# Reordering only the first 2,048 of 3,072 tokens, with GpSimd's lists and gathers spread over six passes

**Profile.** The page is one execution under the profiler, slowest core; times in us unless marked ns, Lnnn a source line. Parts: engine busy times, 40 slices in busy tenths (PEclk is TensorE's granted clock), DMA queues, the critical chain, the costliest instruction groups (busy, mean ns, idle before and its releaser), DMA issues.

```text
span 723.2 us, 13110 instructions
## 1 busy us (share of the span) xinstructions
PE 664.2 (92%) x4868; PEld 557.2 (77%) x4869; DVE 465.2 (64%) x816; ACT 321.0 (44%) x502; POOL 198.3 (27%) x222
## 2 busy tenths in 40 slices
PE   5999956998879999959999999989999999999995
PEld 4778834997769999848788888868888887888883
DVE  4778868565546666628798886158888616877500
ACT  3445414454435555526455645144554523545210
POOL 7312213757644544740610002600000220000021
PEclk9999987999979999979999999999999999999998
DMA  8999936764726655640531111511111111110011
GB/s 302 411 343 326 361 130 220 229 207 131 235 91 216 227 202 201 227 143 1 185 114 59 58 59 45 160 59 59 58 59 48 55 59 44 59 59 29 1 73 44
DMA packets 31846, 101.05 MB, mean 140 GB/s; under 512 B 6380, under 2 KB 6524, under 8 KB 31680
## 3 DMA queue, kind: packets, MB, share of 16 engines
q1 hardware_dynamic: 24096, 82.93, 33.2%
q0 software_dynamic: 7712, 17.61, 7.0%
HBM read 87.12 MB, written 16.80 MB: 144 GB/s over the span
## 4 chain that ended last, share of the span: by engine, by line
PE 48%; POOL 4%; issue 3%; DVE 1%; DMA 1%; ACT 1%; POOLq 0%; DVEq 0%; ACTq 0%
PE ps_c L1468 8%; PE ps_c L1469 7%; PE ps_c L1470 7%; PE ps_b L1470 4%; PE ps_b L1469 4%; PE ps_b L1468 4%; POOL f_in L637 2%; PE ps_f L1470 2%; PE ps_f L1469 2%; PE ps_f L1468 2%; PE ps_a L1469 2%; PE ps_a L1470 2%; PE ps_a L1468 2%; PE ps_a L1508 1%; DMA f_in<-x_dram,order 1%
## 5 line engine op out<-in xcount | busy, mean ns | idle before, releaser
L1105 DVE TENSOR_TENSOR w_lo<-raw,w_hi 128x1024 fp32r<-128x1024 f32 x64 | 80.1, 1262 | 60.3 <-ACT w_hi L732 60.3
L673 POOL DMA_INDIRECT out<-f_out,order x24 | 25.7, 1072 | 315.0 <-ACT f_out L691 313.1
L732 ACT ACTIVATE w_hi<-raw 128x1024 fp32r<-128x1024 f32 x64 | 67.8, 1059 | 74.7 <-PE ps_y L1470 62.2
L1468 PE MATMUL ps_c<-c_hi,u_lo 128*128 128x512 f32 x216 | 85.6, 396 | 5.3 <-ACT f_p L691 3.5
L1128 DVE TENSOR_TENSOR u_lo<-u_f,u_hi 128x1792 fp32r<-128x1792 f32 x27 | 54.7, 2024 | 53.3 <-ACT u_hi L722 50.6
L1469 PE MATMUL ps_c<-c_lo,u_hi 128*128 128x512 f32 x216 | 84.3, 390 | 0.0
L1470 PE MATMUL ps_c<-c_hi,u_hi 128*128 128x512 f32 x216 | 84.2, 390 | 0.0
L1468 PE MATMUL ps_h<-x_hi,w_lo 128*128 128x256 f32 x256 | 72.3, 283 | 1.6 <-DVE w_lo L1105 1.3
L1470 PE MATMUL ps_h<-x_hi,w_hi 128*128 128x256 f32 x256 | 72.4, 283 | 0.0
L1469 PE MATMUL ps_h<-x_lo,w_hi 128*128 128x256 f32 x256 | 72.4, 283 | 0.0
L691 ACT ACTIVATE f_u<-ps_c 128x512 f32<-128x512 f32 x58 | 34.7, 598 | 70.3 <-PE ps_c L1470 68.0
(11 more groups left out here) (213 smaller groups left out, 1533.6 us busy)
## 6 DMA issues: line engine op xcount, KB each, us to landing
raw<-wpack SPq DMA_DIRECT2D x64, 512.0 KB, 4.0
u_f<-wunit SPq DMA_DIRECT2D x27, 512.0 KB, 3.3
v_sb<-vW SPq DMA_DIRECT2D x32, 390.0 KB, 5.7
k_sb<-kT SPq DMA_DIRECT2D x32, 250.0 KB, 5.2
q_sb<-qT SPq DMA_DIRECT2D x16, 384.0 KB, 6.0
x_dram<-x_buf SPq DMA_DIRECT2D x4, 1536.0 KB, 11.7
o_f<-wout SPq DMA_DIRECT2D x1, 1536.0 KB, 6.3
order_dram<-token,place POOLq DMA_INDIRECT x24
```

The source lines that it names most:

```text
L673: pool.indirect_dma_start(out=out[:, :], out_offset=bass.IndirectOffsetOnAxis(ap=order[:, n:n + 1], axis=0), in_=f_out[:, t % OUTS, :], in ...
L732: act.activation(w_hi[c % RING][:, :], raw[:, c % RAW, :], ACT.Copy).then_inc(s_whi, 1)
L1105: dve.tensor_tensor(w_lo[c % RING][:, :], raw[:, c % RAW, :], w_hi[c % RING][:, :].bitcast(F32), ALU.subtract).then_inc(s_wlo, 1)
L1468: pe.matmul(out_, a_lo, b_hi, start=first, stop=False, skip_group_check=goes_on)
```

**Timings so far.**

- time, median of 3 runs: 727.25 us (725.46 to 728.51)
- the profiled execution: its time, its span: 725.01 us, 723.2 us
- TensorE matmul busy: 664.2 us (92%)
- VectorE, ScalarE, GpSimd busy: 465.2, 321.0, 198.3 us
- granted TensorE clock, mean: 0.967
- list writes, 24: 26.8 us, mean 1.115 us
- row gathers for the dense layer, 24: 30.5 us, mean 1.271 us
- output writes, 24: 25.7 us, mean 1.072 us

**Reference program.**

```python
# attention: 4 batches x 8 heads x 768 tokens x 64; window of 32 + 24 keys and 8 memory keys
do_compute = x @ w_skip > 0
xc = x[do_compute]
e_idx = np.argmax(xc @ w_gate, axis=1)                 # 8 experts, 512 -> 1024 -> 512
h = np.maximum(xc[mask] @ w1[e], 0.0)                  # mask = (e_idx == e)
y[mask] = gate_w[mask, None] * (h @ w2[e])
out[do_compute] = xc + y
# then, for all 3,072 tokens:
h = np.maximum(np.maximum(x @ w1, x @ w2), x @ w3)     # 512 -> 768
return h @ w_out
```

**Modification.** Only the first 2,048 tokens (16 tiles of 128, `LT`) are put in an order with the skipped ones first; the third group is tokens 2,048 to 3,071 in their own order. It is loaded by one plain transfer and stored by eight plain transfers, both issued by SyncE. There are 16 list writes instead of 24: five before the write-back of pass 0 and three behind it, four before that of pass 1 and four behind it. The first group's eight gathers are issued two in each of the four passes ahead of the last, each pair with a wait for its landing ahead of the pass's write-back. `SPARE` goes from 2 to 5 and `MINT` from 5 to 8: `rest` is the number of passes less five, and if fewer than 1,024 of the first 2,048 tokens are skipped, five passes are added instead of two. Index blocks per expert tile number 38 instead of 42.

```diff
-MINT = 5
-SPARE = 2
-TILES = NT // TOK + E - 1 + SPARE
-NBLK = TB * TILES
+MINT = 8
+SPARE = 5
+EXPERT_TILES = NT // TOK + E - 1
+TILES = EXPERT_TILES + SPARE
+NBLK = TB * EXPERT_TILES
+LT = 2 * TG
+LISTED = LT * P
...
             for g in range(NG):
+                if g == 1:
+
+                    sp.wait_ge(s_ftr, 4)
+                    sp.dma_start(f_in[:, :, :], x_dram[LISTED:NT, :].rearrange("(t p) c -> p t c", p=P))\
+                        .then_inc(s_frest, 16)
...
+            for t in range(TG):
+                sp.wait_ge(s_out, LT + t + 1)
+                sp.dma_start(out[LISTED + t * P:LISTED + (t + 1) * P, :], f_out[:, t % OUTS, :])\
+                    .then_inc(s_olast[t % OUTS], 16)
...
-            def put_rows(i, more):
+            def put_rows(i, more, meanwhile=None):
...
+                if meanwhile is not None:
+                    meanwhile()
                 pool.wait_ge(s_scat, i * (16 * TB) + 16 * TB)
                 pool.sem_inc(s_landed, 1)
...
-            list_tokens(0, NTT // 2)
-            put_rows(0, True)
+            list_tokens(0, 5)
+            put_rows(0, True, lambda: list_tokens(5, 8))
             take_rows(1)
             next_rows(1)
-            list_tokens(NTT // 2, NTT)
-            put_rows(1, True)
-            pool.wait_ge(s_listed, 16 * NTT)
+            list_tokens(8, 12)
+            put_rows(1, True, lambda: list_tokens(12, LT))
+            pool.wait_ge(s_listed, 16 * LT)
             pool.dma_start(order[:, :], order_dram.rearrange("(p t) o -> p (t o)", p=P)).then_inc(s_order, 16)
...
-            i = rest
-            take_rows(i)
-            next_rows(i)
-            pool.wait_ge(s_order, 16)
-            load_rows(0, s_fin)
-            pool.wait_ge(s_fin, 16 * TG)
-            put_rows(i, True)
-            i = rest + 1
+            for j in range(SPARE - 1):
+                i = rest + j
+                take_rows(i)
+                next_rows(i)
+                if j == 0:
+                    pool.wait_ge(s_order, 16)
+                load_rows(0, 2 * j, 2 * j + 2)
+                pool.wait_ge(s_fin, 32 * j + 32)
+                put_rows(i, True)
+            i = rest + SPARE - 1
             take_rows(i)
             put_rows(i, False)
...
             pool.wait_ge(s_ftr, 2)
-            load_rows(1, s_fin)
-            for g in range(NG):
+            load_rows(1, 0, TG)
+            for g in range(2):
                 for t in range(TG):
-                    if t == TG // 2 and g + 2 < NG:
-                        pool.wait_ge(s_ftr, 2 * g + 4)
-                        load_rows(g + 2, s_fin)
                     store_rows(g, t)
...
-            step(dve.tensor_scalar(spare[:, :], total[0:1, E:E1], float(GT), float(SPARE), ALU.is_lt, ALU.mult),
+            step(dve.tensor_reduce(skipped[:, :], ps_cnt[:, 0:LT, E], AX.X, ALU.add), wait=False)
...
+            step(dve.tensor_scalar(spare[:, :], skipped[0:1, :], float(GT), float(SPARE), ALU.is_lt, ALU.mult),
```

More of the change, by code:

```diff
@@ L119, in build @@
         ident = sb("ident", [P, P])
-        idx = sb("idx", [P, NBLK], I32)
-        gidx = sb("gidx", [P, NBLK], I32)
+        idx = sb("idx", [P, TB * TILES], I32)
+        gidx = sb("gidx", [P, TB * TILES], I32)
         table = sb("table", [1, 32], I32)
@@ L138, in build @@
         idx_q = sb("idx_q", [P, TB], I32)
[L140 to L143, removed]
+        token = sb("token", [P, LT], I32)
+        token_f = sb("token_f", [P, LT])
+        place = sb("place", [P, LT], I32)
+        order = sb("order", [P, LT], I32)
         gate = sb("gate", [P, NTT])
@@ L198, in build @@
             texp = sb("texp", [1, TILES])
+            skipped = sb("skipped", [P, 1])
             spare = sb("spare", [1, 1])
             tcount = sb("tcount", [1, 1])
[L201 to L206, removed]
+            behind_skip = sb("behind_skip", [P, LT])
+            ahead = sb("ahead", [P, LT])
+            moved = sb("moved", [P, LT])
+            place_n = sb("place_n", [P, LT], I32)
+            place_blk = sb("place_blk", [P, LT], I32)
+            place_row = sb("place_row", [P, LT], I32)
             slot = sb("slot", [P, NTT, E])
@@ L359, in build @@
         s_fin = sem("s_fin")
+        s_frest = sem("s_frest")
+        s_olast = [sem(f"s_olast{i}") for i in range(OUTS)]
         s_place = sem("s_place")
@@ L467, in _ @@
             sp.dma_start(gate_dram.rearrange("(p t) o -> p (t o)", p=P), gate[:, :]).then_inc(s_gst, 16)
-            with sp.Fori(0, rest + 1) as i:
+            with sp.Fori(0, rest + SPARE - 1) as i:
                 e_now = sp.value_load(table[0:1, bass.ds(i, 1)], min_val=0, max_val=E - 1)
@@ L474, in _ @@
                     load_chunk(e_next, c, i * FB + FB + c + 1)
-            last = rest + 1
+            last = rest + SPARE - 1
             e_last = sp.value_load(table[0:1, bass.ds(last, 1)], min_val=0, max_val=E - 1)
@@ L517, in routing_constants @@
                 pool.memset(ones[:, :], 1.0).then_inc(s_rc, 1)
-                pool.iota(token[:, :], pattern=[[P, NTT]], base=0, channel_multiplier=1).then_inc(s_rc, 1)
-                pool.iota(token_f[:, :], pattern=[[P, NTT]], base=0, channel_multiplier=1,
+                pool.iota(token[:, :], pattern=[[P, LT]], base=0, channel_multiplier=1).then_inc(s_rc, 1)
+                pool.iota(token_f[:, :], pattern=[[P, LT]], base=0, channel_multiplier=1,
                           allow_small_or_imprecise_dtypes=True).then_inc(s_rc, 1)
@@ L552, in _ @@
             pool.memset(g_in[:, :], 0.0).then_inc(s_clr, 1)
+            pool.memset(idx[:, NBLK:], NOWHERE).then_inc(s_clr, 1)
+            pool.memset(gidx[:, NBLK:], NOWHERE).then_inc(s_clr, 1)
             pool.wait_ge(s_table, 1)
-            rest = pool.value_load(table[0:1, TILES:TILES + 1], min_val=MINT - 2, max_val=TILES - 2)
+            rest = pool.value_load(table[0:1, TILES:TILES + 1], min_val=MINT - SPARE, max_val=TILES - SPARE)
             bound = pool.to_reg(NT - 1)
+            listed_bound = pool.to_reg(LISTED - 1)
             pool.wait_ge(s_xst, 16 * B)
-            pool.wait_ge(s_clr, 2)
+            pool.wait_ge(s_clr, 4)
             pool.wait_ge(s_route, 1)
@@ L631, in list_tokens, with load_rows @@
                         in_=token[:, t:t + 1], in_offset=None,
-                        bounds_check=bound, oob_is_err=False).then_inc(s_listed, 16)
-            def load_rows(g, signal):
-                for t in range(TG):
+                        bounds_check=listed_bound, oob_is_err=False).then_inc(s_listed, 16)
+            def load_rows(g, t0, t1):
+                for t in range(t0, t1):
                     at = g * TG + t
                     pool.indirect_dma_start(
-                        out=f_in[:, t, :], out_offset=None, in_=x_dram[:, :],
+                        out=f_in[:, t, :], out_offset=None, in_=x_dram[0:LISTED, :],
                         in_offset=bass.IndirectOffsetOnAxis(ap=order[:, at:at + 1], axis=0),
-                        bounds_check=bound, oob_is_err=False).then_inc(signal, 16)
+                        bounds_check=listed_bound, oob_is_err=False).then_inc(s_fin, 16)
             take_rows(0)
@@ L673, in store_rows @@
                 pool.indirect_dma_start(
-                    out=out[:, :], out_offset=bass.IndirectOffsetOnAxis(ap=order[:, n:n + 1], axis=0),
+                    out=out[0:LISTED, :], out_offset=bass.IndirectOffsetOnAxis(ap=order[:, n:n + 1], axis=0),
                     in_=f_out[:, t % OUTS, :], in_offset=None,
-                    bounds_check=bound, oob_is_err=False).then_inc(s_ost[t % OUTS], 16)
+                    bounds_check=listed_bound, oob_is_err=False).then_inc(s_ost[t % OUTS], 16)
             pool.wait_ge(s_ftr, 2)
-            load_rows(1, s_fin)
-            for g in range(NG):
+            load_rows(1, 0, TG)
+            for g in range(2):
                 for t in range(TG):
-                    if t == TG // 2 and g + 2 < NG:
-                        pool.wait_ge(s_ftr, 2 * g + 4)
-                        load_rows(g + 2, s_fin)
                     store_rows(g, t)
@@ L746, in hidden_high @@
                 act.activation(h_hi[f % 2][:, :], ps_h[f % 2][:, :], ACT.Relu).then_inc(s_hhi, 1)
-            with act.Fori(0, rest + 1) as i:
+            with act.Fori(0, rest + SPARE - 1) as i:
                 for f in range(FB):
@@ L874, in rows_out @@
                 act.wait_ge(s_ff, n + 1)
-                if n >= OUTS:
+                if n >= LT + OUTS:
+                    act.wait_ge(s_olast[t % OUTS], t // OUTS * 16)
+                elif n >= OUTS:
                     act.wait_ge(s_ost[t % OUTS], n // OUTS * 16)
                 act_copy(f_out[:, t % OUTS, :], out_bank(t)[:, :]).then_inc(s_out, 1)
-            last = rest + 1
+            last = rest + SPARE - 1
             for f in range(FB):
@@ L1023, in _ @@
             step(dve.tensor_reduce(total[:, :], ps_cnt[:, :, :].rearrange("p t e -> p e t"), AX.X, ALU.add))
```

(26 more changed lines are left out.)

23 lines of the change are left out of this document (12 added, 11 removed).

**Outcome.** Change in run time: -4.3%.

The kernel after took 695.38 us (median of 4 runs, 695.16 to 698.29), the kernel before beside it 727.52 us: a ratio of 0.957, with a 95% interval of 0.954 to 0.960. The prediction had the direction, but its 713 us (704 to 721) was too timid: 32 us were saved, not 14. In a second series the kernel after took 696.32 us, ratio 0.962 (0.958 to 0.966).

A forecast was written before the change was run, and what follows sets the result against it. TensorE was taken to bound the kernel, so only its waits for GpSimd counted: 27 us at stake less 15 coming back saves 12, plus 2 in the dense part; 727 - 12 - 2 = 713 us, range 704 to 721.

The forecast's parts named there:

- What was at stake in the passes: Eight expert passes: TensorE waits 10.6 us for token rows, 10.2 for the first group's rows, clock 6; some 27 us.
- What comes back: Passes with gathers and pass 1: GpSimd's late write-backs and the clock's part return 15 of the 27 us.
- the gathers and their landing waits: Four passes before the last: 8.1 us of GpSimd work in 5.5 idle; TensorE waits about 7 us.
- the last list's landing: Pass 1: four list writes behind the write-back, then GpSimd waits for the last to land; about 5 us late, once.
- the clock: Low TensorE clock after waits: 6 us of the stake, from two dips; 3 of the 15 us coming back.
- the 2.6 forecast: Four passes before the last: each write-back 2.6 us late; three of these reach a later gather of token rows.
- Output of the first group: Dense part: loading the third group held up GpSimd's output writes; of that 3.5 us wait, 2 come off.
- The end: End of the program: the plain output writes were taken as even, no gain or loss.
- The way to slower: Fewer than 1,024 skipped among the first 2,048 tokens adds five passes of 23.4 us, about 830 us; unlikely; slower 0.10.

**Why the forecast was right in direction and half the size.**

The main cause of the measured gain (727.5 to 695.4 us in the medians, 29.8 us between the profiled executions) is that TensorE lost less time to GpSimd's work in two places. 11.8 us came off passes 1 to 3, in which GpSimd issues the list writes, now 16 instead of 24, and 10.0 us off the start of the dense layer, where all of the first group's gathers had been issued at the last moment. Another 5.8 us came off the end of the program and 3.7 us off the first group's output; 2.6 us were given back in the passes that carry the gathers. The prediction was 713 us, a gain of 14: 27 at stake less 15 that come back, and 2 in the dense layer. Against the profiles it was 7.4 us too high in what comes back, 1.7 too low in the dense layer and 5.8 too low at the end. Either of the two large errors alone would have left the time at 706 or 707; together they put it at 700. Point by point:

**What was at stake in the passes: right.** It was put at 27 us, idle and low clock together. Passes 1 to 3 took 84.7 us where three undisturbed ones take 70.3, and the stretch to the first output copy took 137.4 us where it takes 125.1 when the rows are there in time: 14.4 and 12.3, 26.7 us in all. The single waits behind the first of these were not as steady as the forecast took them. In one execution token rows ended all of TensorE's waits there (10.6 us). In two others with the same 24 list writes they ended 4.1 us and none, while TensorE waited for VectorE's low parts of the hidden values, or for nothing that the profile names; 16.6 and 11.6 us were lost. The loss with 24 list writes is thus shown three times (11.6 to 16.6 us), and with 16 it was 2.6 to 5.5 us in the nine profiles in which GpSimd still waited there for the last one to land. That it comes only through late token rows is not shown.

**What comes back: the step that failed in the passes.** It was put at 15 us: 7 for the gathers and their landing waits, 5 for the last list's landing, 3 for the clock. Against undisturbed stretches it was 7.6 us: 2.6 in passes 4 to 6, 2.7 in passes 1 to 3, 2.4 in front of the first transposes. In the second profile of the same kernel it was 7.0, split as 1.0, 4.2 and 1.9. Three reasons:

- More of the lateness was free than the 1 us or so that was allowed once. GpSimd's write-backs did leave late, 5.0 us behind the start of the instruction that writes the results instead of 1.6, three times, and 3.4 us more is even above the 2.6 forecast. But the rows gathered behind them are needed 20.2 us after that instruction starts, and the first two times TensorE had them 15.7 and 17.6 us after the write-back's start. So some 3 and 1 us of lateness were free, and the three late write-backs cost TensorE 0.6, 2.0 and 0 us.
- The late write-backs do not add up from pass to pass as the forecast had it. GpSimd waited for no other engine's results in these passes, and its own round came to 24.0 and 25.4 us, 0.6 and 2.0 more than TensorE's 23.4. The landing waits in these rounds were 2.8 and 2.7 us, not the 4.47 us measured behind a burst of eight gathers. With the landing waits taken out, the passes ran at 23.4 us and the wait at the first transposes went as well: 692.5 us, where the kernel after beside it took 696.3.
- The clock cost less. In the first profile it was granted in full after waits of up to 2.2 us, in all three stretches looked at. In the second it fell to 0.57 over 4 us behind a wait of the same 2.24 us, and that cost 1.5 us. 3 us had been set aside.

**What the gains are due to: shown for the gathers, by elimination for the lists.** With all eight gathers back in one pass the 9.5 us wait was back and the kernel took 703.7 us. With the 16 lists all ahead of the write-backs, the stretch from pass 0's to pass 6's results was 146.0 us, as in the kernel after (145.8): their place behind the write-back is not what pays, which leaves their smaller number.

**Output of the first group: right mechanism; the wait was right and the clock behind it was left out.** The third group's eight gathers had held back two output writes; ScalarE then waited 8.8 us for a free buffer, and TensorE 2.2 us for ScalarE. The forecast took off 2 us. The distance between the first output copies of groups one and two fell by 3.7 us, from 126.98 to 123.28 us, and in the kernel before with the plain load alone it was 123.28 us too, to the hundredth. In another execution in which the eight gathers were still in their place it was 125.38 us, with the same wait of 2.2 us and full clock behind it. So 2.1 us belong to the wait and 1.6 us to the clock, which was 0.89 over the 15 us around the wait in the profile that the forecast was made from.

**The end: the step that was missing.** "The plain writes at the end I take as even" was wrong by 5.8 us, and this is the largest single error beside what comes back. Each engine closes the program with an instruction named DRAIN. GpSimd's takes 8.1 to 10.5 us from its last transfer on, and in the kernel before the other engines waited for it. The kernel before issued its last output from GpSimd at 715 us, had everything in memory at 718 and ended at 723.2. With the third group's output given to SyncE, that DRAIN lies inside the kernel, 122 us ahead of its end. With the eight plain writes given back to GpSimd the kernel took 704.2 us, and the end took 7.2 us more than in the kernel after; with seven of them it took 700.4 us and the end 3.0 us more. The span ended 9.4 and 9.3 us behind GpSimd's last transfer. Of the 5.8 us, 4.9 are the DRAIN and 0.9 the writing, from the last copy's start until all has landed: 3.8 us before, 2.9 after. The Trainium skill, page DMA: Bandwidth & Descriptors, section Specifications, gives about 1 us to the first byte for a transfer issued by GpSimd and about 0.6 for one by SyncE. By this the change of issuer would be worth 0.4 us once, and the writing agrees: it took 3.4 us with plain writes issued by GpSimd, 0.5 more than by SyncE. The DRAIN comes on top of it. The chain of waits of the kernel before had a line for GpSimd's queue at 714.93 us as its last link; that was the hint that I passed over.

**The way to slower: rightly called unlikely.** Five more passes would have given some 830 us. Eight passes ran in both kernels, so at least 1,024 of the first 2,048 tokens were skipped.

**Open:** what the DRAIN does in its 8 to 10 us, and why it varies, was not settled; no run has a GpSimd that issues no transfers. Nor was why the clock fell behind a wait of 2.24 us in one execution and not in another of the same kernel, nor what TensorE's other waits in passes 1 and 2 of the kernel before come from. The 1.15 us ahead of the passes lie within the 2.7 us by which that stretch varied.

**What to carry to other kernels.**

Measure slack from when a buffer's content is needed (here 20.2 us behind the results), not from the idle time of the engine that fetches it, before pricing a late transfer; idle time tells only when it becomes late. Look at the last rows of every engine: here the program ended 8.3 to 10.7 us behind the last transfer that GpSimd issued, so let it finish early and give plain transfers at the end to another engine. Waiting for a transfer whose data nobody needs yet can cost more than issuing it: taking out the landing waits of the gathers, moving the one for the lists out of a busy pass, and issuing the eight gathers four each in two passes instead of two each in four, took the kernel from 695.4 to 688.6 us. Before a difference of 1 or 2 us is put down to a wait, look at the granted clock behind it in a second profile.

**What the runs showed of the hardware that was not expected.**

- GpSimd's closing DRAIN takes 8.1 to 10.5 us in fourteen profiles: 8.1 in the kernel before, 10.5 in its two variants, 9.1 to 9.9 in the kernel after and its variants; SyncE's takes 13 ns. It takes as long when GpSimd's last transfers are plain (9.1 and 9.2 us) as when they are indexed (8.1 to 10.5 us), and also when 120 us of the kernel are still to come (9.2 and 10.5 us).
- The landing of a pair of gathers was waited for 2.7 to 4.3 us in the kernel after (up to 4.8 in its second profile), against 4.5 us behind a burst of eight. The profile's page gives 2.0 us from issue to landing for a 256 KB output write issued by SyncE, and 2.7 us was the median for those that GpSimd issued in the kernel before.
- The same wait of 2.24 us of TensorE, in two executions of one kernel, was followed by full clock in one and by a granted clock of 0.57 over 4 us in the other, at a price of 1.5 us.
